# Attention and two MoE layers on one core: dots mostly in a tile's first half-steps, routing in the thirteenth; in the first tile values rounded ahead of paired weight splits, and a softmax centred by VectorE

### Which function is being tuned?

```python
# chunked attention: 8 x 8 heads, 576 positions in 9 chunks of 64, head_dim 64
scores = scale * q_c @ k_c.T ; attn = softmax(scores) ; x = attn @ v_c      # x: 4608 x 512
# dense layer, d_ff = 2048
r = maximum(x @ w_in, 0) ; x2 = (s * r * r + b) @ w_out
# routed layer, 8 experts, F = 1024
do_compute = x2 @ w_skip > 0
logits = x2 @ w_gate ; e = argmax(logits) ; gate = softmax(logits)[e]
out = x2 ; out[do_compute] += gate * (maximum(x2 @ w1[e], 0) @ w2[e])
```

### What does the change do?

In a steady tile the 27 dots were dealt over fourteen steps (1, 3, 1, 3, ..., 1, 2) and `route_a` stood at the end of step 13, counted from 0. Now the dots are dealt over steps 0 to 11 (2, 4, 1, 4, 1, 3, 1, 3, 1, 3, 1, 3) and `route_a` stands at the end of step 12; `route_b` stays in step 14. For the tile without attention the plan comes out as it was.

In the first tile stage D goes before `g` on ScalarE and VectorE; the weight splits are one a step in steps 0 to 3, then two in each odd step; and the softmax of the six chunks subtracts the row maximum with one VectorE operation and takes one exponential, where ScalarE took a bias and four exponentials.

```diff
-        DOTS_BY = {True: [0], False: [0]}
-        for attend, by in DOTS_BY.items():
-            for f in range(RANK_AT[attend]):
-                by.append(min(by[-1] + (3 if f % 2 or not attend else 1), DOTS))
+        ROUTE_AT = {True: 12, False: 8}
+        DOTS_AT = {True: (2, 4, 1, 4, 1, 3, 1, 3, 1, 3, 1, 3), False: (3,) * 9}
+        DOTS_BY = {attend: [0, *itertools.accumulate(per_step)] for attend, per_step in DOTS_AT.items()}
+        def splits_at(f):
+            if f < 4:
+                return [EARLY + f]
+            return range(EARLY + f - 1, min(EARLY + f + 1, JOBS)) if f % 2 else []
...
 ScalarE, attention
-                if stage == "B2":
+                if stage == "B2" and n < 2 * CPT:
+                    act.wait_ge(first_centred, n + 1)
+                    act.activation(probs[:, c % 2, :, :], probs[:, c % 2, :, :], ACT.Exp, scale=SCALE).then_inc(exp_done, 1)
+                elif stage == "B2":
                     act.wait_ge(max_done, n + 1)
...
 ScalarE, tile
-                    order = {1: "AgCDB", FT - 1: "DgCAB"}.get(f, "CgBAD")
+                    order = {1: "AgCDB", FT - 1: "DgCAB"}.get(f, "CgBAD" if route else "CDgBA")
-                    if not route and EARLY + f < JOBS:
-                        split(EARLY + f)
+                    for job in splits_at(f) if not route else ():
+                        split(job)
...
 VectorE, attention, stage B
                     dve.tensor_reduce(row_max[:, :], probs[:, c % 2, :, :], AX.X, ALU.max).then_inc(max_done, 1)
+                    if n < 2 * CPT:
+                        dve.wait_ge(max_done, n + 1)
+                        dve.tensor_tensor(probs[:, c % 2, :, :], probs[:, c % 2, :, :],
+                                          row_max[:, :].unsqueeze(2).broadcast_to([P, 4, CHUNK]),
+                                          ALU.subtract).then_inc(first_centred, 1)
...
 VectorE, tile
-                    order = "DCBg" if f == FT - 1 else "CgBD"
+                    order = "DCBg" if f == FT - 1 else "CgBD" if route else "CDgB"
-                    if route and f < RANK_AT[attend]:
+                    if route and f < len(DOTS_AT[attend]):
                         dots(i - 1, DOTS_BY[attend][f], DOTS_BY[attend][f + 1])
-                    if route and f == RANK_AT[attend] - 1:
+                    if route and f == ROUTE_AT[attend]:
                         route_a(i - 1)
-                    if not route and EARLY + f < JOBS:
-                        split(EARLY + f)
+                    for job in splits_at(f) if not route else ():
+                        split(job)
```

More of the change, by code:

```diff
@@ L1 @@
+import itertools
 from contextlib import ExitStack
@@ L316, in chunked_attention_moe @@
         RANK_AT = {True: 14, False: 9}
-        DOTS_BY = {True: [0], False: [0]}
-        for attend, by in DOTS_BY.items():
-            for f in range(RANK_AT[attend]):
-                by.append(min(by[-1] + (3 if f % 2 or not attend else 1), DOTS))
-            assert by[-1] == DOTS
+        ROUTE_AT = {True: 12, False: 8}
+        DOTS_AT = {True: (2, 4, 1, 4, 1, 3, 1, 3, 1, 3, 1, 3), False: (3,) * 9}
+        DOTS_BY = {attend: [0, *itertools.accumulate(per_step)] for attend, per_step in DOTS_AT.items()}
+        assert all(by[-1] == DOTS for by in DOTS_BY.values())
         def stages(f):
@@ L991, in attention @@
                     last.then_inc(scores_kept, 1)
-                if stage == "B2":
+                if stage == "B2" and n < 2 * CPT:
+                    act.wait_ge(first_centred, n + 1)
+                    act.activation(probs[:, c % 2, :, :], probs[:, c % 2, :, :], ACT.Exp, scale=SCALE).then_inc(exp_done, 1)
+                elif stage == "B2":
                     act.wait_ge(max_done, n + 1)
                     act.activation(row_bias[:, :], row_max[:, :], ACT.Copy, scale=-SCALE).then_inc(row_bias_done, 1)
-                    act.wait_ge(row_bias_done, n - CPT + 1)
+                    act.wait_ge(row_bias_done, n - 2 * CPT + 1)
                     for h in range(4):
```

### What did one profiled run look like?

The page is one execution under the profiler, slowest core; times in us unless marked ns, Lnnn a source line. Parts: engine busy times, 40 slices in busy tenths (PEclk is TensorE's granted clock), DMA queues, the critical chain, the costliest instruction groups (busy, mean ns, idle before and its releaser), DMA issues.

```text
span 1331.5 us, 20832 instructions
## 1 busy us (share of the span) xinstructions
PE 1308.4 (98%) x6926; PEld 1151.4 (86%) x6926; DVE 929.7 (70%) x2177; ACT 803.4 (60%) x1801; POOL 379.2 (28%) x342
## 2 busy tenths in 40 slices
PE   9999999999999999999999999999999999999999
PEld 8888989898998989899898989988887878888887
DVE  4886979788797978879797987977649772322322
ACT  5886757577685857667585766745538652222222
POOL 5652323232332324233232323311111111111111
DMA  7522303031130303113130311233729641111110
GB/s 289 181 92 81 123 25 123 29 119 49 50 112 27 119 28 119 48 53 111 37 111 25 121 46 52 80 130 82 255 60 325 233 148 47 40 46 39 47 39 27
DMA packets 61578, 125.45 MB, mean 94 GB/s; under 512 B 11848, under 2 KB 20296, under 8 KB 61360
## 3 DMA queue, kind: packets, MB, share of 16 engines
q1 hardware_dynamic: 44496, 89.76, 20.1%
q10 hardware_dynamic: 10880, 20.97, 4.6%
q0 software_dynamic: 6112, 13.56, 3.3%
HBM read 99.93 MB, written 27.08 MB: 95 GB/s over the span
## 4 chain that ended last, share of the span: by engine, by line
PE 94%; DVE 3%; issue 2%; ACT 1%; ACTq 0%; DVEq 0%
PE h_ps L742 30%; PE y_ps L757 29%; PE y_ps L868 12%; PE h_ps L854 11%; PE pair_ps L723 4%; PE pair_ps L706 2%; PE pair_ps L862 2%; DVE weights_lo L1259 1%; PE t_ps L713 1%; PE t_ps L840 1%; PE h_ps L668 1%; DVE g_lo L1265 0%; DVE weights_lo L1250 0%; PE pair_ps L676 0%; PE y_ps L676 0%
## 5 line engine op out<-in xcount | busy, mean ns | idle before, releaser
L742 PE MATMUL h_ps<-rows_t_hi,weights_lo 128*128 128x384 f32 (+1 forms) x772 | 260.9, 338 | 0.0
L742 PE MATMUL h_ps<-rows_t_hi,weights_hi 128*128 128x384 f32 (+1 forms) x772 | 260.2, 337 | 0.0
L742 PE MATMUL h_ps<-rows_t_lo,weights_hi 128*128 128x384 f32 (+1 forms) x772 | 258.9, 335 | 0.0
L1286 DVE SCALAR_TENSOR_TENSOR products<-scratch,wide 128x512 f32<-128x512 f32 x297 | 239.6, 807 | 7.4
L1049 ACT ACTIVATE scratch<-h_ps 128x384 f32<-128x384 f32 x192 | 94.3, 491 | 227.8 <-PE h_ps L742 225.7
L757 PE MATMUL y_ps<-weights_hi,g_lo 128*128 128x512 f32 x576 | 228.0, 396 | 1.4 <-DVE g_lo L1265 1.4
L757 PE MATMUL y_ps<-weights_lo,g_hi 128*128 128x512 f32 x576 | 226.5, 393 | 0.0
L757 PE MATMUL y_ps<-weights_hi,g_hi 128*128 128x512 f32 x576 | 225.6, 392 | 0.0
L1265 DVE TENSOR_TENSOR g_lo<-scratch,g_hi 128x384 fp32r<-128x384 f32 x192 | 119.4, 622 | 84.6 <-ACT g_hi L975 82.3
L975 ACT ACTIVATE rows_t_hi<-pair_ps 64x256 fp32r<-64x256 f32 (+2 forms) x195 | 86.0, 441 | 117.5 <-PE pair_ps L862 113.9
L742 PEld LDWEIGHTS h_ps<-rows_t_hi,weights_lo 128*128 128x128 f32 x772 | 145.1, 188 | 12.0 <-DVE rows_t_lo L1219 4.2
(11 more groups left out here) (185 smaller groups left out, 2463.7 us busy)
## 6 DMA issues: line engine op xcount, KB each, us to landing
qk_raw<-in_qk SPq DMA_DIRECT2D x66, 512.0 KB, 3.3
expert_raw<-in_w ACTq DMA_DIRECT2D x30, 512.0 KB, 6.0
expert_raw<-in_w SPq DMA_DIRECT2D x22, 512.0 KB, 6.2
out<-scratch SPq DMA_DIRECT2D x12, 768.0 KB, 3.7
x_rows<-scratch SPq DMA_DIRECT2D x12, 768.0 KB, 5.6
v_raw<-in_v SPq DMA_DIRECT2D x66, 128.0 KB, 2.1
scratch<-in_w ACTq DMA_DIRECT2D x10, 512.0 KB, 5.2
wide<-in_w_out SPq DMA_DIRECT2D x7, 512.0 KB, 4.6
```

Source lines behind the costliest of these rows:

```text
L742: mm = pe.matmul(h_ps[f % 2][:, begin:end], w[:, f // PAIR, kt, fs], x[:, z, kt, begin:end], start=kt == 0 and n == 0, stop=kt == KT - 1 a ...
L1286: dve.scalar_tensor_tensor(products[:, :], x2_sb[:, t, :], 1.0, gate_w[:, e, :], ALU.mult, ALU.mult, accum_out=logits[:, t, e:e + 1]).then ...
```

### How long did it take before?

| | before |
|---|---|
| time, median of 3 runs | 1332.46 us (1332.02 to 1334.45) |
| profiled execution | 1333.28 us, span 1331.5 us |
| TensorE matmul busy | 1308.4 us, 98% |
| VectorE busy | 929.7 us, 70% |
| ScalarE busy | 803.4 us, 60% |
| GpSimd busy | 379.2 us, 28% |
| granted TensorE clock | 1.00 |

### Did it help?

Change in run time: -0.88%.

| | before | after |
|---|---|---|
| time, median | 1332.24 us (1331.69 to 1334.45) | 1320.84 us (1319.73 to 1322.22) |
| profiled execution | 1333.28 us, span 1331.5 us | 1320.78 us, span 1319.0 us |
| TensorE matmul busy | 1308.4 us | 1306.3 us |
| VectorE busy | 929.7 us | 927.4 us |
| ScalarE busy | 803.4 us | 798.2 us |

The kernel became 11.4 us faster: ratio 0.9912, 95% interval 0.9895 to 0.9929. The busy times hardly moved. What went away is waiting.

The account below looks back on a forecast made before the run. The prediction took TensorE to bound the attention stage, held up once a steady tile by VectorE's late rounding. It summed 1332.5 - 17 (steady tiles) + 2 (early dots) - 2 (first tile) = 1315.5 us, range 1309.5 to 1322.

Parts of the forecast that it names:

- The main cause: Steady attention tiles: rounding the last chunk's probabilities begins about 1.8 us earlier, before TensorE asks, removing its 1.16 us wait.
- The size of a steady tile's gain: Steady attention tiles: 1.16 us wait, 0.24 us slow value product, estimated 0.3 us slow matmuls; 1.7 us a tile, 17 in ten.
- The last term: Steady tiles, behind the last chunk's value product: an estimated 0.3 us of slow matmuls a tile would go.
- The cost of the early dots: First step of steady tiles: two dots instead of one while GpSimd splits q and k; charged 0.2 us a tile, 2 us.
- the collision that the prediction named: First step of steady tiles: a dot meeting GpSimd's q and k splits takes 1.40 us instead of about 0.7; GpSimd is held up too.
- The first tile: First tile: 4.4 us of TensorE waits in four score products partly move to other operands; 2 us counted as gain.
- The feared loss: Steady tiles: five dots in steps three and four and routing ahead of g_lo cost over 2 us each, about 1336 us; slower: 0.02.

### Why was the prediction right in its cause and direction, and 5 us too high in its gain?

The prediction gave 1315.5 us with a range of 1309.5 to 1322; the kernel took 1320.84 us, inside the range, near its upper end.

**The main cause, right.** In the kernel before, once in each steady tile TensorE waited 1.16 us for the last chunk's value product, because VectorE put two dots (1.5 us) and the first routing part (2.0 us) ahead of rounding that chunk's probabilities. The change takes both away, VectorE begins that rounding 1.8 us earlier against TensorE's work, the wait is gone, and a steady tile falls from 77.14 to 75.85 us, nine of them by 11.6 us. With this part alone, the first tile left as it was, the kernel was 9.6 us faster; this is the main cause of the 11.4 us.

**What of it did the work.** The prediction took dots and routing together. With the first routing part put back into step 13 and the dots left in steps 0 to 11, the tiles stayed at 75.86 us and the ratio to the kernel before was 0.9911, that of the full change. VectorE finished that rounding at 177.55 us and TensorE could have used it at 176.49, so VectorE needed to be about 1.1 us earlier, and the two dots are 1.5 us (timeline of VectorE before, tile 1; the routing part begins at 174.69):

```profile
173.22 0.69 DVE L1286 SCALAR_TENSOR_TENSOR products<-scratch,wide 128x512 f32<-128x512 f32 x1
...
173.95 0.69 DVE L1286 SCALAR_TENSOR_TENSOR products<-scratch,wide 128x512 f32<-128x512 f32 x1
```

Taking the dots away is enough. Moving the routing was not needed for the gain, and it cost nothing either.

**The size of a steady tile's gain, wrong.** The sum had 1.16 us of wait, 0.24 us of a slowly restarting value product, and an estimated 0.3 us of slow matmuls behind them. The first two are gone, 1.40 us. The last term doesn't exist: in the trace after, with no wait ahead, the h products right behind the value product take 1.58 us, the x2 product behind the ranking 2.20 us and the h product behind it 2.29 us, as in the trace before (the chain of the kernel before, tile 1 and tile 2):

```profile
178.60 1.58 PE h_ps L742 x9
...
257.54 2.20 PE y_ps L757 x9
259.74 2.31 PE h_ps L742 x12
```

The latter two are slow for a reason that the change doesn't touch. The term made the forecast 3 us too high in ten tiles.

**The cost of the early dots, charged at half its size, and the first steady tile, missed.** The sum charged 0.2 us in each of ten tiles, 2 us, for early dots that meet GpSimd. In nine tiles the cost is about 0.1 us each (1.40 - 1.29; whether GpSimd is the reason for this rest is not shown). In the first steady tile, tile 1, it is 2.8 us: that tile became 1.44 us longer where 1.40 us of wait and slow restart had gone. There the second dot of step 0 meets GpSimd's q and k splits and takes 1.66 us instead of 0.69, then g_lo of step 2 takes 1.64 us instead of 0.55; TensorE is 0.5 us late when it comes to chunk 0's value product, and waits 2.1 us more. With that dot moved to step 2, g_lo took 0.55 us again, the wait fell to 0.85 us, and tile 1 to 72.99 us from 74.73. So the collision that the prediction named is real, but it costs in one tile and not evenly. VectorE comes to that dot 0.8 us later against TensorE's x2 product of step 0 than in tile 2. ScalarE's bias operation stands ahead of its first relu in tile 1 (timeline of ScalarE after), which I take for the reason, untested:

```profile
104.44 0.69 ACT L1103 ACTIVATE bias<-pair_ps,columns 128x512 f32<-128x512 f32 x1 [3.14 <-PE pair_ps L811]
105.03 0.48 ACT L1058 ACTIVATE scratch<-h_ps 128x384 f32<-128x384 f32 x1
```

The steady part therefore comes out as 10 x 1.40 - 2.8 - 9 x 0.11 = 10.2 us, where the forecast had 17 - 2 = 15; the trace has the same 10.2 (11.6 - 1.44). The first tile came out as forecast, and what is left between these sums and the medians, 0.9 us, is within what the untouched stretches vary from trace to trace.

**The feared loss.** The forecast named one way to end slower: up to five dots in steps 3 and 4 and the routing ahead of g_lo. Routing ahead of g_lo held nothing up: TensorE works through that place without a gap. The early dots do press, but only on chunk 0's value product: with the same eleven dots by the end of step 3, dealt 1, 4, 2, 4 instead of 2, 4, 1, 4, that product waited about 0.8 us in every tile, each steady tile took 76.74 us instead of 75.85, and the kernel 1325.87 us. So the change sits close to an edge: its 2 in step 0 uses idle time of VectorE, a 2 in step 2 does not.

**The first tile, right in size, half right in cause.** The sum counted 2 us; alone, this part made the kernel 2.0 us faster, and the first tile went from 85.44 to 83.34 us. The 4.4 us of waits ahead of score products are gone and 1.6 us of waits ahead of value products have come: that the waits partly move was forecast. The prediction gave the gain to the order of D, g and the splits and called the centring neutral. Run apart, order and pairing with the old softmax gave 84.81 us, the centred softmax with the old order 86.46 us. Neither is the gain by itself, so the size was met partly by luck. VectorE is busy 78% of the first tile before and 84% after, and its operations with two SBUF operands take up to 1.1 us longer where GpSimd is at work (a weight split 2.32 us instead of 1.21). At the chunk that was followed through the traces, centring ends the softmax 1.0 us earlier; with the old order a weight split of 2.31 us instead of 1.22 takes that back, with the new order the rounding of `x`, 0.86 us in either place, stands there instead. That this is why the parts depend on each other is my reading of that chunk; no run isolates it, and order and pairing were not run apart.

### What carries over to other kernels?

Behind a wait that ends late, find how much earlier the releasing engine must be (here 1.1 us), and then which single move gives that much; a second move may add nothing. Before charging an engine restart to a wait, look for the same slow instructions in a place where no wait stands ahead. When filler work is moved, each slot has its own price: put it where the engine idles anyway, check the first repetition of the loop apart from the steady ones, and check what another engine does with SBUF at that moment.

### What was not expected of the hardware?

One 0.7 us dot, moved from step 0 to step 2 with nothing else changed, made each of nine tiles 0.9 us longer. VectorE operations on two SBUF operands were stretched by GpSimd's splits by up to 1.1 us (0.69 to 1.82 us for a dot, 0.55 to 1.64 us for g_lo), and the split on GpSimd is stretched in turn, from 1.29 to 1.75 us. VectorE operations with one operand in PSUM (the score sum, the rounding of the probabilities) kept 0.86 us for the pair beside GpSimd's work, and `tensor_reduce` kept 0.42 us. An operation with one small SBUF operand did not: the `tensor_scalar` on 128x4 values in the softmax, 0.17 us alone, often took 0.68 us in the steady tiles and up to 1.31 us in the first tile.
